# The first unit's masks on VectorE, weights split through PSUM, and another order of the opening and of ScalarE's copies

## The diff under test

For unit 0 the masked products and the identity addition move from GpSimd to VectorE; all other units keep them on GpSimd. A weight step's scaled f32 value is now written by ScalarE to a PSUM bank (those of the MLP, in turn), from which ScalarE makes the high part and VectorE the low part. The steady MLP no longer waits chunk by chunk: its first block waits for all weights. In the opening, q_raw alone is zeroed before the first signal, only the padding of kn, kc_hi and kc_lo is zeroed after it, the identity columns of levels 2 and 3 and the scaling of the constants come after the first keys' work has begun, and the identity columns of levels 4 to 7 are written in slots -3 and -2. In ScalarE's inversion steps the copy of the step itself now comes ahead of the copy of the Gram block of the step before. The core of the diff:

```diff
@@ -139,6 +139,7 @@
 
 
 MASKED = 5
+FIRST_MASKS_AFTER = {"GA3": ["1a", "1b", "2"], "P1": ["3"], "Z2": ["4"], "Z3": ["5"]}
 MASKS_AFTER = {"GA1": ["1a"], "GA3": ["1b", "2"], "P2": ["3"], "T2": ["4"], "P3": ["5"]}
@@ -438,6 +454,8 @@
 
         W_STEPS = [("weights", (n, i)) for n in range(len(W_CHUNKS)) for i in range(W_SPLIT)]
         SET_UP = {c: W_STEPS[(c + 3) * len(W_STEPS) // 3:(c + 4) * len(W_STEPS) // 3] for c in (-3, -2, -1)}
+        SET_UP[-3] = SET_UP[-3] + [("diagonal", level) for level in (4, 5)]
+        SET_UP[-2] = [("diagonal", level) for level in (6, 7)] + SET_UP[-2]
         X_SPLIT = (6, 8, 10)
         W2_T = 4
         W2_CHUNKS = [("i", k) for k in range(KT)] + [("o", c) for c in range(F2 // W2_T)]
@@ -521,7 +541,7 @@
             def load_w(n):
                 kind, k = W_CHUNKS[n]
                 if n >= 2:
-                    sp.wait_ge(s_wlo, W_SPLIT * (n - 1))
+                    sp.wait_ge(s_wup, W_SPLIT * (n - 1))
                 if kind == "o":
                     src = w_out.rearrange("(c t p) n -> c p t n", t=FT, p=P)[k]
                     dst = stage[:, n % 2, :].rearrange("p (t n) -> p t n", t=FT)
@@ -534,9 +554,9 @@
             sp.dma_start(ident[:, :], consts).then_inc(s_const, 16)
             sp.dma_start(const16[:, :, :], consts16.rearrange("p (n c) -> p n c", n=2 + LEVELS)).then_inc(s_const, 16)
             sp.dma_start(g_col[:, :], rms_g).then_inc(s_const, 16)
-            load_k(Unit(1))
             sp.wait_ge(s_ready, 1)
             load_q(Unit(0))
+            load_k(Unit(1))
             load_w(0)
             load_w(1)
             load_q(Unit(1))
@@ -612,6 +632,8 @@
 
             def query(step, u):
                 if step == "q_lo":
+                    if u.c == 0:
+                        pool.wait_ge(s_prep, prep_n(u, "kn"))
                     pool.wait_ge(s_qhi, u.count(1, 1))
                     nc.gpsimd.tensor_tensor(kq_lo[:, u.tri, :, 1, :], q_raw[:, u.par, :, :], kq_hi[:, u.tri, :, 1, :], ALU.subtract).then_inc(s_qlo, 1)
@@ -644,6 +666,8 @@
                 elif step == "P2":
                     pool.wait_ge(s_kchi, u.count(1, 1))
                     nc.gpsimd.tensor_tensor(kc_lo[:, u.tri, :, 0:D], kc[:, :, :], kc_hi[:, u.tri, :, 0:D], ALU.subtract).then_inc(s_kclo, 1)
+                if u.c == 0:
+                    return
                 for mask in MASKS_AFTER.get(step, ()):
                     masked(mask, u)
                 if step == "GA3":
@@ -665,20 +689,22 @@
             def nothing(step, u):
                 pass
 
+            def settle():
+                pool.wait_ge(s_const, 48)
+                pool.wait_ge(s_causal, 1)
+
             pool.wait_ge(s_ready, 1)
-            pool.wait_ge(s_const, 48)
-            pool.wait_ge(s_causal, 1)
             phase1_slots({"prep": prep, "inv": inv, "chain": nothing, "norm": norm, "xT": nothing, "query": query, "keys": prep, "eps": prep, "mlp": nothing, "x2": nothing,
-                          "weights": nothing, "weights2": nothing}, POOL_LEAD, lambda: None)
+                          "diagonal": nothing, "weights": nothing, "weights2": nothing}, POOL_LEAD, settle, lambda: None)
 
 
         @block.scalar
         def _(act):
             def inv(step, u):
+                copies(step, u)
                 n = imm(u, step) - 1
                 if n > 0:
                     high_of(Unit(IMM_STEP[n][0]), IMM_STEP[n][1])
-                copies(step, u)
 
             def high_of(u, step):
@@ -806,7 +832,13 @@
                 kind, k = W_CHUNKS[n]
                 hi, _ = weight_parts(kind, k)
                 scale = O_SCALE if kind == "o" else g_col[:, k:k + 1]
-                nc.scalar.activation(hi[:, cols], stage[:, n % 2, cols], ACT.Copy, scale=scale).then_inc(s_whi, 1)
+                k = n * W_SPLIT + i
+                if k >= 2:
+                    act.wait_ge(s_wlo, k - 1)
+                up = w_bank(k)
+                nc.scalar.activation(up[:, :], stage[:, n % 2, cols], ACT.Copy, scale=scale).then_inc(s_wup, 1)
+                act.wait_ge(s_wup, k + 1)
+                nc.scalar.copy(hi[:, cols], up[:, :]).then_inc(s_whi, 1)
 
             def split_x(t, k):
                 loads = t.c // 2 + 1
@@ -824,17 +856,23 @@
                 hi, _, src = weight2_parts(n, i)
                 nc.scalar.activation(hi, src, ACT.Copy, scale=W_SCALE if n < KT else O_SCALE).then_inc(s_w2hi, 1)
 
-            act.wait_ge(s_const, 48)
-            act.wait_ge(s_ready, 1)
-            nc.scalar.preload_act_table_set("silu_and_others")
-            for level in range(2, LEVELS + 1):
+            def diagonal(level, _=None):
+
                 eye, dst = ident16, Pm[:, level - 2, :, :]
                 if level <= MASKED:
                     eye, dst = columns(eye, level, 1), columns(dst, level, 1)
                 nc.scalar.copy(dst, eye.unsqueeze(1).to_broadcast(list(dst.shape))).then_inc(s_eye, 1)
-            act.wait_ge(s_causal, 1)
+
+            def settle():
+                act.wait_ge(s_const, 48)
+                for level in (2, 3):
+                    diagonal(level)
+                act.wait_ge(s_causal, 1)
+
+            nc.scalar.preload_act_table_set("silu_and_others")
+            act.wait_ge(s_ready, 1)
             phase1_slots({"prep": prep, "keys": prep, "eps": prep, "query": query, "inv": inv, "chain": chain, "norm": norm, "xT": xT, "mlp": mlp, "x2": x2_out,
-                               "weights": weights, "weights2": weights2}, ACT_LEAD, first_x)
+                               "diagonal": diagonal, "weights": weights, "weights2": weights2}, ACT_LEAD, settle, first_x)
 
 
             nc.scalar.preload_act_table_set("mish")
@@ -891,6 +929,8 @@
                 if step == "eps":
                     return
                 if step == "inv":
+                    if u.c == 0:
+                        settle()
                     dve.wait_ge(s_len, u.count(1, 1))
                     nc.vector.tensor_scalar(y, y, 1e-6, 1.0 / K_SCALE, ALU.add, ALU.mult).then_inc(s_prep, 1)
                 dve.wait_ge(s_prep, u.count(PREP_N, PREP.index(step)))
@@ -927,7 +967,31 @@
                     nc.vector.tensor_tensor(NA_lo[:, u.tri, h:h + 3:2, :, :], src.rearrange("p (m w t) -> p m w t", m=2, w=2),
                                             NA_hi[:, u.tri, h:h + 3:2, :, :], ALU.subtract).then_inc(s_iev, 1)
 
+            def first_masked(which):
+                u, level = Unit(0), int(which[0])
+                hs = slice(0, H)
+                if level == 1:
+                    half = "ab".index(which[1])
+                    hs = slice(half * HH, (half + 1) * HH)
+                    dve.wait_ge(s_nhi, gram(u, 2 * half + 1))
+                elif level > 2:
+                    dve.wait_ge(s_imm, imm(u, "P1" if level == 3 else f"P{level - 2}"))
+                    if level == 3:
+                        dve.wait_ge(s_tt1, u.count(1, 1))
+                mask = const16[:, level, :].unsqueeze(1).to_broadcast([P, hs.stop - hs.start, P])
+                nc.vector.tensor_tensor(Noff[:, u.par, level % 2, hs, :], NA_hi[:, u.tri, hs, 0, :], mask, ALU.mult).then_inc(s_pm0, 1)
+
             def inv(step, u):
+                evict(step, u)
+                if u.c == 0:
+                    if step == "P1":
+                        dve.wait_ge(s_pm0, FIRST_MASKS.index("1b") + 1)
+                        nc.vector.tensor_tensor(Tt[:, u.par, :, :], Noff[:, u.par, 1, :, :],
+                                                ident16.unsqueeze(1).to_broadcast([P, H, P]), ALU.add).then_inc(s_tt1, 1)
+                    for mask in FIRST_MASKS_AFTER.get(step, ()):
+                        first_masked(mask)
+
+            def evict(step, u):
                 n = imm(u, step)
                 for back, kind in ((2, "GA"), (1, "KT")):
                     if n > back and IMM_STEP[n - back][1][:2] == kind:
@@ -1003,9 +1067,7 @@
                 cols = slice(i * DFF // W_SPLIT, (i + 1) * DFF // W_SPLIT)
                 kind, k = W_CHUNKS[n]
                 hi, lo = weight_parts(kind, k)
-                scale = O_SCALE if kind == "o" else g_col[:, k:k + 1]
-                nc.vector.scalar_tensor_tensor(lo[:, cols], stage[:, n % 2, cols], scale, hi[:, cols],
-                                               ALU.mult, ALU.subtract).then_inc(s_wlo, 1)
+                nc.vector.tensor_tensor(lo[:, cols], w_bank(n * W_SPLIT + i)[:, :], hi[:, cols], ALU.subtract).then_inc(s_wlo, 1)
 
             def split_x(t, k):
                 dve.wait_ge(s_xhi, t.count(KT, k + 1))
@@ -1023,22 +1085,27 @@
                 nc.vector.scalar_tensor_tensor(lo, src, W_SCALE if n < KT else O_SCALE, hi, ALU.mult, ALU.subtract).then_inc(s_w2lo, 1)
 
 
-            for x in (kc_hi[:, :, :, :], kc_lo[:, :, :, :], kn[:, :, :], q_raw[:, :, :, :], St[:, :, :], S_hi[:, :, :], S_lo[:, :, :]):
-                nc.vector.memset(x, 0.0).then_inc(s_zero, 1)
+            def settle():
```

(66 more changed lines are left out.)

## What the kernel has to compute

```python
k_n = k / (norm(k) + 1e-6)
for t in range(S):                       # 4 sequences x 768 tokens, 8 heads, head size 48
    y[:, :, t] = einsum('bhd,bhde->bhe', q[:, :, t], state)
    v_old = einsum('bhde,bhd->bhe', state, k_n[:, :, t])
    state += beta[t] * outer(k_n[:, :, t], v[:, :, t] - v_old)
xn = y / sqrt(mean(y * y) + 1e-6) * rms_g        # 3072 tokens x 384
x2 = (silu(xn @ w_gate) * (xn @ w_val)) @ w_out  # 384 -> 1536 -> 384
h = x2 @ w2_in                                   # 384 -> 2048
out = (h * tanh(softplus(h))) @ w2_out           # 2048 -> 384
```

## Baseline

| | |
|---|---|
| time, median of 3 | 1137.21 us |
| profiled execution | 1135.02 us, span 1133.2 us |
| busy, share of the span | PE 94%, ACT 56%, DVE 49%, POOL 40% |
| mean granted TensorE clock | 0.992 |
| chain that ended last | PE 90%, POOL 4%, DVE 2%, ACT 1%, issue 2% |

### Profiler output for the unedited kernel

One profiled execution on the slowest core, in us unless ns is written; L12 is line 12 of the kernel. 1 busy time (PEld: TensorE's weight loads), 2 busy tenths in 40 slices (PEclk: granted clock), 3 DMA queues, 4 the chain that ended last, 5 costly groups with the idle time before them and its releaser, 6 DMA issues.

```text
span 1133.2 us, 36364 instructions
## 1 busy us (share of the span) xinstructions
PE 1070.7 (94%) x15964; PEld 830.1 (73%) x15964; DVE 553.4 (49%) x1021; ACT 629.7 (56%) x1217; POOL 457.7 (40%) x315
## 2 busy tenths in 40 slices
PE   1577999999999999999999999999999999999998
PEld 0346999999999999999999999974444444444443
DVE  5887666666666666666666653354122222212111
ACT  4576777777777777777766765464232333333322
POOL 2777666666666666666666662000000000000000
PEclk9979999999999999999999999999999999999999
DMA  3340111011011101111111000250000001010000
GB/s 118 118 112 24 30 29 33 25 39 33 26 31 38 30 25 37 31 31 31 31 31 31 17 17 10 101 174 28 28 29 28 29 1 56 1 56 1 29 1 28
DMA packets 40332, 44.47 MB, mean 39 GB/s; under 512 B 6000, under 2 KB 34288, under 8 KB 39792
## 3 DMA queue, kind: packets, MB, share of 16 engines
q1 hardware_dynamic: 40176, 42.15, 12.4%
HBM read 32.70 MB, written 9.44 MB: 37 GB/s over the span
## 4 chain that ended last, share of the span: by engine, by line
PE 90%; POOL 4%; DVE 2%; issue 2%; ACT 1%; DMA 0%; SPq 0%; ACTq 0%; DVEq 0%; POOLq 0%
PE bank L1232 25%; PE bank L1270 16%; PE bank L1285 16%; PE bank L1245 13%; PE bank L1140 3%; PE bank L1114 3%; PE bank L1156 3%; PE bank L1154 2%; POOL Noff L635 2%; PE bank L1196 1%; PE bank L1192 1%; PE bank L1173 1%; PE bank L1203 1%; PE bank L1094 1%; PE bank L1183 1%
## 5 line engine op out<-in xcount | busy, mean ns | idle before, releaser
L635 POOL TENSOR_TENSOR Noff<-NA_hi,const 128x512 f16<-128x512 f16 (+1 forms) x144 | 261.6, 1832 | 117.6 <-ACT NA_hi L689 117.6
L1048 DVE TENSOR_TENSOR g_lo<-gg,g_hi 128x512 f16<-128x512 f32 x96 | 66.4, 692 | 258.7 <-ACT gg L849 258.6
L846 ACT ACTIVATE g_hi<-bank 128x512 f16<-128x512 f32 x96 | 57.3, 597 | 235.3 <-PE bank L1270 235.3
L1232 PE MATMUL bank<-xT_hi,wv_hi 128*128 128x128 f16 x864 | 156.4, 219 | 2.0 <-DVE hid_lo L998 2.0
L1232 PE MATMUL bank<-xT_hi,wg_hi 128*128 128x128 f16 x864 | 157.7, 219 | 0.0
L1232 PE MATMUL bank<-xT_lo,wg_hi 128*128 128x128 f16 x864 | 157.6, 219 | 0.0
L1232 PE MATMUL bank<-xT_hi,wg_lo 128*128 128x128 f16 x864 | 157.5, 219 | 0.0
L1245 PE MATMUL bank<-hid_hi,wo_hi 128*128 128x128 f16 x864 | 156.3, 219 | 1.2 <-DVE hid_lo L998 1.2
L1232 PE MATMUL bank<-xT_lo,wv_hi 128*128 128x128 f16 x864 | 156.3, 219 | 0.0
L1232 PE MATMUL bank<-xT_hi,wv_lo 128*128 128x128 f16 x864 | 156.2, 219 | 0.0
L1245 PE MATMUL bank<-hid_lo,wo_hi 128*128 128x128 f16 x864 | 156.0, 219 | 0.0
(11 more groups left out here) (149 smaller groups left out, 2950.1 us busy)
## 6 DMA issues: line engine op xcount, KB each, us to landing
stage<-w_out SPq DMA_DIRECT2D x7, 768.0 KB, 4.9
k_raw<-k_tok SPq DMA_DIRECT2D x24, 192.0 KB, 2.4
q_raw<-q_col SPq DMA_DIRECT2D x48, 96.0 KB, 2.7
v_raw<-v_tok SPq DMA_DIRECT2D x24, 192.0 KB, 2.8
x_col<-x2T SPq DMA_DIRECT2D x24, 192.0 KB, 2.1
xt<-x_col SPq DMA_DIRECT2D x6, 768.0 KB, 4.8
out_col<-ot SPq DMA_DIRECT2D x6, 768.0 KB, 3.5
stage<-w_in SPq DMA_DIRECT2D x3, 1024.0 KB, 5.1
```

Of the source, the lines that this page charges most:

```text
L635: nc.gpsimd.tensor_tensor(Noff[:, u.par, level % 2, hs, :], NA_hi[:, u.tri, hs, 0, :], mask, ALU.mult).then_inc(s_pm, 1)
L846: nc.scalar.activation(g_hi[:, x.f % 4, :], HB[x.f % 4][:, :], ACT.Mish, scale=1.0 / W_SCALE).then_inc(s_ghi, 1)
L1048: nc.vector.tensor_tensor(g_lo[:, x.f % 4, :], gg[:, x.f % 2, :], g_hi[:, x.f % 4, :], ALU.subtract).then_inc(s_glo, 1)
L1232: mm = nc.tensor.matmul(out[:, m * P:(m + 1) * P], w[:, k, f * P:(f + 1) * P], x[:, u.par, k, :], start=(k == 0 and i == 0), stop=(k == KT ...
```

## A guess before measuring

From about 110 us on TensorE was taken to bound the kernel, so nearly all the worth lay in the set-up before. The terms -5.5 - 2.5 + 0 = -8 us gave 1129.2 us, range 1123.5 to 1134.5.

## Timing with the edit

The kernel now needs 0.98% less time.

The changed kernel takes 1125.47 us, the median of four runs from 1125.19 to 1126.10 us, against 1137.19 us for the kernel before, measured beside it: a ratio of 0.9902, with a 95% interval from 0.9890 to 0.9913, or 11 us less. The profiled execution took 1125.45 us, with a span of 1123.5 us (1133.2 us before).

A forecast was written before the change was run, and what follows sets the result against it.

The forecast's parts named there:

- the opening: Start of the kernel: square at about 4 us, first transpose at 9 to 9.5 us; counted as -5.5 us.
- the first unit's masks: Set-up slot -3: unit 0's four large masks of 2.4 us each leave GpSimd, taking off 2 to 3 us.
- the weights: Slots -2 and -1: 13.5 us off VectorE's low parts against 16 us of added ScalarE copies, counted as cancelling.
- the order of ScalarE's copies: Steady state: worth 0, since at most 3.4 us in 400 are idle on PE.
- the rival: Slots -2 and -1 wait for ScalarE, each 5 to 6 us longer, Gram blocks late: 1141 us; slower had 0.05.

## Afterwards

### Why the prediction was right in its time and wrong in its sum

The forecast was 1129.2 us with a range from 1123.5 to 1134.5 us and 0.87 for faster; measured were 1125.5 us, inside the range and 3.7 us below the forecast. The sum behind it was -5.5 us for the opening, -2.5 us for the first unit's masks, 0 for the weights, and 0 for the order of ScalarE's copies. Two of its four terms failed, the masks and the order.

**The main cause of the gain is the order of ScalarE's copies, and it was put at 0.** With only the old order put back, the changed kernel took 1135.0 us, a ratio of 0.9992 to the kernel before: without the new order nothing of the gain is left. With only the new order, the kernel before took 1130.1 us (0.9950), and with the new order at the single step T4 it took 1129.4 us (0.9933). In the traces the steady unit takes 27.77 us in place of 28.18 us, and 0.40 us in each of eighteen such periods make 7.3 of the 9.7 us by which the profiled spans differ. The mechanism: ScalarE waited for VectorE's scaled Gram block (1.6 us idle) ahead of its copy of T4's result, which was ready to be made, and TensorE's next step of that inverse, P5, needs that copy. T4's copy first fills this wait with useful work, and TensorE no longer stands at P5.

The step that failed was the reading of idle time. The prediction saw 3.4 us of idle time on TensorE in 400 us, called it an upper bound, and then took 0 of it. Two errors lie in this. An idle 0.24 us that recurs in every period is one dependency, and the first thing to ask of a reordering of copies is whether it feeds that dependency; over eighteen periods it alone gave 4.3 us (0.24 x 18). And the bound was none: with the wait gone, each period fell by 0.40 us. The matmul just ahead of the stand is recorded with 0.22 us, while in dense work the next one starts 0.05 to 0.06 us after it, so the record hides some 0.16 us of every stand. From start to start, P5's first matmul came 0.46 us after the one before it with the old order, and 0.05 us with the new one. The period between two equal events, such as the write of Tt that comes once per unit (28.18 us before), is the measure to trust.

**The opening was forecast at -5.5 us. Added to the new order alone it brought 5.4 us** (from 1130.1 to 1124.7 us), and its removal from the changed kernel cost 7.6 us (1133.1 us). The mechanism was right: the square of the first keys starts at 3.46 us (forecast 4) and the first transpose at 7.74 us (forecast 9 to 9.5). The size came out in part by luck, as two errors offset each other. From the square to the transpose it takes 4.3 us and not the 5.1 us assumed: VectorE's first scaling of the lengths took 0.17 us in place of 1.11 us, now that the change holds GpSimd's first kq_lo, which ran beside it before, until the keys are written. And the first weight step ate more than the 1 us allowed: the transpose is 7.9 us earlier, the first Gram matmuls behind it only 5.1 us (14.39 against 19.49 us), since VectorE's kq_lo came behind a low part that waited for the first weights to land. That the lead reaches the end is shown with the new order, where the old opening moved the fifth unit's Tt by 7.9 us. With the old order put back in the changed kernel the first transpose was as early (7.62 us), and the fifth unit's Tt only 0.6 us earlier than before. No run has the old order and the new opening without the masks and the split through PSUM, so whether the order or these parts take the lead there is open.

**The masks of the first unit were forecast at -2.5 us, and they are worth nothing**: with them on GpSimd again the kernel took 1125.7 us, and the second unit's Tt is at 51.95 us, against 52.10 us without. The prediction saw what GpSimd is freed of, and counted nothing for what VectorE then does later. With the masks on VectorE the first masked matmuls start 1.2 us earlier, but VectorE's next NA_lo comes behind its masks and the Tt, and the matmuls that need it start 1.2 us later (29.81 against 28.60 us). An operation of 2.4 us that becomes one of 0.68 us saves only what it alone was holding up, and it delays what stands behind it on the new engine.

**The weights were forecast to cancel, and within the noise they do.** VectorE's low parts fell from 1.2 us to 0.69 us as forecast from NA_lo's row, and ScalarE paid with 27 copies of 0.59 us. The prediction spoke of low parts with one operand in SBUF; before the change both of their tensor inputs, the staged weights and the high part, were in SBUF. With the weights split from SBUF again the kernel took 1126.6 us, a ratio of 0.9916 (0.9901 to 0.9931) against 0.9902 (0.9890 to 0.9913) for the changed kernel, whose intervals overlap. With the opening and the order alone, and neither of the other parts, it took 1124.7 us. Of the rival, in which ScalarE becomes what slots -2 and -1 wait for, the path came true and the price did not. The chain of waits from 40 to 112 us has ScalarE and VectorE in the changed kernel, and GpSimd's masks with the weights split from SBUF, as in the kernel before. The summary line of each, as far as the view gives it:

```profile
by line: issue 13.0%; DVE bank L1008 10.1%; ACT bank L839 9.9%; PE bank L1299 5.6%; ACT Tt L753 4.8%; DVE NA_lo L967 3.8%; ACT Tm L753 3.7%; ACT wo_hi L841 3.7%; ACT Pm L746 3.5%; DVE Pm L1014 3.4%; ACT wv_hi L841 3.4%; DVE wv_lo L1070 2.7%
```
```profile
by line: POOL Noff L657 25.9%; issue 23.4%; DVE bank L1002 7.8%; POOL Tt L677 7.0%; POOL kq_lo L638 3.7%; DVE NA_lo L961 3.0%; PE bank L1295 2.9%; DVE wv_lo L1065 2.6%; POOL small L631 2.6%; PE bank L1177 2.5%; POOL S_lo L687 1.9%; DVE Pm L
```

The slot between the second and third unit's Tt took 29.8 us where it had taken 26.7 us, with ScalarE busy in 23.0 of the 25 us from 40 to 65 us. The prediction priced this rival at 5 to 6 us per slot. The slot became about 3 us longer and the next one 1 us; but with the weights split from SBUF the same slot took 28.8 us, so by these profiles about 1 us of the 3 us goes with the split through PSUM.

So the parts that were forecast at -8 us together, opening, masks and weights, brought 5.4 us on top of the order, and the order, forecast at 0, brought 5.6 us by itself. The time fell into the range because the error on the masks hid a part of the error on the order. Open is how the gain divides inside the set-up: the effects of the parts there do not add. In the profiles the new order came with a fifth unit 2.5 us later in the old set-up and 1.8 us earlier in the new one, and the masks with the split through PSUM seem to cost 3 us with the old opening and nothing with the new one. The granted clock differs between these profiles in the set-up as well, so one profile of each does not settle amounts of this size.

### What to carry to other kernels

Where a bound engine has a short idle time that recurs once per period, find the copy that ends it and look at what the copying engine does just ahead: a copy whose input is ready should not stand behind one that waits for a third engine. Take the worth of such a wait from the period between equal events, or from the starts of TensorE's instructions, not from its idle time. A faster operation in the set-up of a pipeline is worth only what it alone holds up. An earlier first input can move everything behind it, but follow its lead to the place where the bound engine takes over: here one kernel kept it, and another, with the old order of the copies, had nearly none of it left. To learn what a part brings, undo it alone, add it alone, and undo the likely useless parts together.

### What the runs showed of the hardware

- In dense work a matmul of 128x128 was recorded with 0.22 us while the next one started 0.05 to 0.06 us after it, at a granted clock of 1.00. A stand of TensorE of 0.40 us, from start to start, was recorded as 0.24 us of idle time, and the period of a unit fell by 0.40 us when it went.
- A scaled subtraction on VectorE of 128x512 with both tensor inputs in SBUF took 0.744 us while GpSimd was little used (the gate weights with the weights split from SBUF and the masks on VectorE) and 1.623 us in the mean of nine while GpSimd ran its masks for part of the time (the value weights of the same run). The plain subtraction with one of the two inputs in PSUM took 0.68 to 0.69 us in both stretches of the changed kernel. The Trainium skill, SBUF — State Buffer, section "Who interferes with whom", says that a VectorE instruction with two SBUF inputs contends with a GpSimd instruction that reads SBUF, and that one with at most one SBUF input, outside the 2-port performance modes, does not; the traces agree.
- The other side shows it as well: GpSimd's 128x1024 addition took 2.58 us in the set-up while the low parts read SBUF, and 2.13 us with them reading PSUM and in the steady units.
- The 128x1024 product of two f16 tensors took 0.68 us on VectorE and 2.13 us on GpSimd, a ratio of 3.1.
- The granted clock fell in one run and not in another after a like stand of TensorE. With the new order alone TensorE stood from 108.6 to 110.9 us, and the granted clock was 0.71 from 111 to 112 us, 0.50 (the level of 1.2 GHz) for the next 2 us, and 1.00 again from 115 us. The kernel before stood from 107.9 to 109.9 us, and its clock stayed at 1.00. Part of what such profiles differ by in the set-up can be this.
